# Another order of score tiles and row-maximum pieces on TensorE in the attention stage of a three-stage kernel

## The diff under test

Only TensorE's program changes. In each head, piece 1 moves from before to behind score 1, and piece 2 behind score 2; the queries' transposes come before piece 3 and piece 4 behind score 3; pieces 5 and 6 follow each other behind `turn_out`. The scores, the transposes and the products stay the same ones in the same numbers, and the other engines' programs stay as they are.

```diff
                 score(h, 0)
-                maxima(0, 2)
+                maxima(0, 1)
                 if more:
                     turn_keys(h + 1, "kc", [KT - 1])
                 score(h, 1)
+                maxima(1, 2)
+                score(h, 2)
                 maxima(2, 3)
-                score(h, 2)
-                maxima(3, 4)
                 if more2:
                     turn_queries(h + 2)
+                maxima(3, 4)
+                score(h, 3)
                 maxima(4, 5)
-                score(h, 3)
-                maxima(5, 6)
                 if h > 0:
                     turn_out(h - 1)
-                maxima(6, 7)
+                maxima(5, 7)
                 if h > 0:
                     sum_rows(h - 1)
                 maxima(7, 8)
```

## What the kernel has to compute

```python
def _attn_ref(q, k, v):
    B, H, S, D = q.shape                      # 4, 8, 1152, 64
    factor = 2
    scale = 1.0 / np.sqrt(D)
    q_pool = q.reshape(B, H, S // factor, factor, D).mean(axis=3)
    scores = scale * np.matmul(q_pool, k.transpose(0, 1, 3, 2))
    scores = scores - np.max(scores, axis=-1, keepdims=True)
    attn = np.exp(scores)
    attn = attn / (np.sum(attn, axis=-1, keepdims=True) + 1e-09)
    return np.matmul(attn, v).astype(np.float32)

def reference(**kwargs):
    ...
    attn_out = _attn_ref(**attn_kwargs)
    B, H, S, D = attn_out.shape
    x = np.ascontiguousarray(attn_out.transpose(0, 2, 1, 3)).reshape(B, S, H * D)
    x = _moe_ref(x=x, **moe_kwargs)
    return _moe2_ref(x=x, **moe2_kwargs)
```

## Baseline

| | before |
|---|---|
| time, median of 3 runs | 1213.53 us (1211.07 to 1213.68) |
| the profiled execution's own time | 1213.53 us |
| its span | 1211.8 us |
| TensorE matmuls busy | 1146.5 us (95%) |
| VectorE busy | 662.4 us (55%) |
| ScalarE busy | 544.5 us (45%) |
| GpSimd busy | 508.0 us (42%) |
| granted TensorE clock, mean | 0.985 |

### Its profile

The page is one execution under the profiler, slowest core; times in us unless marked ns, Lnnn a source line. Parts: engine busy times, 40 slices in busy tenths (PEclk is TensorE's granted clock), DMA queues, the critical chain, the costliest instruction groups (busy, mean ns, idle before and its releaser), DMA issues. The chain is left out here.

```text
span 1211.8 us, 19536 instructions
## 1 busy us (share of the span) xinstructions
PE 1146.5 (95%) x7232; PEld 959.3 (79%) x7232; DVE 662.4 (55%) x1497; ACT 544.5 (45%) x1131; POOL 508.0 (42%) x482
## 2 busy tenths in 40 slices
PE   6999999989999999978898989889999999999998
PEld 4777777767777777767777777569898989899896
DVE  4788877867888888736656666744120212112120
ACT  4666666556666666535555656633020201111010
POOL 5788899998888888643222323210000000000000
PEclk9999999999999999989999999989999999999999
DMA  8111111221111111030000001123100101010000
GB/s 201 56 57 57 57 53 50 60 60 58 57 58 58 57 56 34 13 139 1 1 1 31 10 18 49 41 94 110 31 23 1 53 1 52 0 52 0 27 1 27
DMA packets 47559, 54.56 MB, mean 45 GB/s; under 512 B 10992, under 2 KB 29424, under 8 KB 46960
## 3 DMA queue, kind: packets, MB, share of 16 engines
q1 hardware_dynamic: 47472, 53.42, 14.3%
HBM read 43.97 MB, written 9.44 MB: 44 GB/s over the span
## 5 line engine op out<-in xcount | busy, mean ns | idle before, releaser
L545 DVE TENSOR_REDUCE part_max<-psA 128x1 f32<-128x384 f32 x480 | 258.3, 556 | 67.7 <-PE psA L331 45.4
L496 ACT ACTIVATE pT<-psA 128x576 f32<-128x576 f32 x288 | 187.4, 652 | 166.3 <-PE psA L350 157.4
L249 POOL TENSOR_TENSOR pT<-pT 128x576 f32<-128x576 f32 x160 | 229.8, 1437 | 26.3 <-ACT pT L496 4.1
L331 PE MATMUL psA<-kT,qT 128*128 128x384 f32 x480 | 174.5, 388 | 11.5 <-DVE part_max L545 11.0
L364 PE MATMUL psA<-pT,v_raw 128*64 128x288 f32 x1152 | 153.8, 412 | 0.0
L1584 ACT ACTIVATE hid_hi<-psC 128x384 fp32r<-128x384 f32 x96 | 47.2, 492 | 198.8 <-PE psC L1509 198.6
L341 PE MATMUL psA<-qT,kT 128*128 128x288 f32 x576 | 133.3, 313 | 0.4 <-ACT pT L496 0.4
L1603 DVE SCALAR_TENSOR_TENSOR hid_lo<-psC,hid_hi 128x384 fp32r<-128x384 f32 x96 | 53.5, 558 | 138.3 <-ACT hid_hi L1584 138.2
L350 PE MATMUL psA<-qTm,kT 128*128 128x288 f32 x576 | 124.0, 297 | 0.2 <-ACT qTm L482 0.2
L331 PEld LDWEIGHTS psA<-kT,qT 128*128 128x128 f32 x480 | 88.1, 193 | 40.1 <-DVE part_max L545 21.3
L364 PEld LDWEIGHTS psA<-pT,v_raw 128*64 128x64 f32 x1152 | 76.9, 136 | 53.4 <-issue 6.8
(11 more groups left out here) (158 smaller groups left out, 1934.5 us busy)
## 6 DMA issues: line engine op xcount, KB each, us to landing
k_raw<-in_k SPq DMA_DIRECT2D x32, 288.0 KB, 3.0
v_raw<-in_v SPq DMA_DIRECT2D x32, 288.0 KB, 2.8
q_raw<-in_q SPq DMA_DIRECT2D x32, 256.0 KB, 3.3
w_raw<-in_moe_w_ch SPq DMA_DIRECT2D x1, 4096.0 KB, 12.5
u_rows<-x_all SPq DMA_DIRECT2D x16, 256.0 KB, 2.0
w_raw<-in_moe_w_ch SPq DMA_DIRECT2D x16, 256.0 KB, 2.7
u_first<-u_rows SPq DMA_DIRECT2D x3, 768.0 KB, 4.6
u_second<-u_rows SPq DMA_DIRECT2D x3, 768.0 KB, 4.7
```

Source lines behind the costliest of these rows:

```text
L249: nc.gpsimd.tensor_tensor(pT[:, KT, :], pT[:, KT, :], pT[:, j, :], ALU.add).then_inc(part_summed, 1)
L331: nc.tensor.matmul(maxes[n % 2][:, 0:PIECE], qT[h % 3][:, t * P:(t + 1) * P], kT[u][:, c * PIECE:(c + 1) * PIECE], start=True, stop=True). ...
L496: nc.scalar.activation(pT[:, j, :].rearrange("p (a c) -> p a c", a=2), scores[n % 2][:, :, 0:HALF], ACT.Exp, scale=0.5 * float(D) ** -0.5) ...
L545: nc.vector.tensor_reduce(part_max[u][:, t, c:c + 1], maxes[n % 2][:, 0:PIECE], AX.X, ALU.max).then_inc(max_freed[n % 2], 1)
```

## Measured

The edit cost 0.61% of the run time.

| | before | after |
|---|---|---|
| time, median | 1213.07 us (1211.07 to 1213.68, 5 runs) | 1219.75 us (1219.05 to 1222.84, 5 runs) |
| ratio | | 1.0061, 95% interval 1.0043 to 1.0079 |
| profiled execution's own time, span | 1213.53 us, 1211.8 us | 1217.24 us, 1215.5 us |
| nine heads behind the 310 us mark, each | 15.32 us | 15.62 us |
| start of the last fold of row maxima (end of attention) | 509.55 us | 515.76 us |

The kernel became slower by 0.6%. The folds (line 551) mark the heads; between the same two of them, nine heads apart, the table of stretches shows where the time is. The first line is of before, the second of after; columns: stretch, length, then busy time and count of TensorE matmuls, weight loads, VectorE, ScalarE and GpSimd, granted clock, DMA share, GB/s.

A forecast was written before the change was run, and what follows sets the result against it. The prediction took VectorE's reductions and TensorE's matmuls, handing the attention loop to each other, as the bound; 0.45 to 0.5 us of idling over 31 heads, about +14 us, gave 1227.0 us, range 1218.0 to 1231.0 us.

The forecast's parts named there:

- VectorE and TensorE hand the loop to each other, and piece 7 is where the delay passes: In a head's 15.30 us loop, delaying the first six reductions delays piece 7, then the values products and loop length.
- VectorE idles 0.32 us in front of piece 1 and 0.13 to 0.19 us in front of piece 2: After the change, pieces 1 and 2 each follow another score, too late for VectorE, which needs 0.60 us a piece.
- The idling adds up to 0.45 to 0.5 us a head: VectorE's idling before pieces 1 and 2 lengthens each head by 0.45 to 0.5 us; from piece 3 VectorE is fed.
- Merging pieces 5 and 6 gains nothing, as each waits for its bank: On TensorE, putting pieces 5 and 6 together was to gain nothing, since each waits for its bank anyway.
- 31 heads pay: The loss per head was counted for the 31 heads that have maxima, about +14 us in all.
- The way to the other side: Rival: piece 7's start held by TensorE's own order, so heads start exponentials 0.13 us sooner, 1209.5 us; chance of faster 0.05.

## Looking back

### Why the prediction was right in direction and range, and where its sum was off

The main cause of the measured slowdown (1213.07 to 1219.75 us, ratio 1.0061) is that the change brings the sixth row-maximum piece of a head, piece 5, later to VectorE. Piece 5 and piece 7 share a bank, so piece 7 waits for piece 5's reduction, and the fifth score, piece 8 and the values products stand behind piece 7 in TensorE's order. Counted from piece 0, piece 5 starts after 3.28 us instead of 3.06, its reduction starts 0.46 instead of 0.38 us after that, and piece 7 starts 0.30 us later, which is what a head grows by, 15.32 to 15.62 us. The later start is TensorE's own order: the transposes of the output now stand in front of piece 5. What shows it: with only piece 5 moved, and everything else as before, a head took 15.66 us and the kernel 1.0054 times its time; and with reductions cut to 16 of 384 columns the two orders were only 0.11 us a head apart, not 0.30.

Point by point:

- **VectorE and TensorE hand the loop to each other, and piece 7 is where the delay passes: right.** Piece 7 started 0.05 us after piece 5's reduction in both kernels. With halved reductions and the order of before, piece 7 started after 3.89 instead of 4.05 us, set by TensorE's own work, and a head fell from 15.32 to 14.84 us (the rest of that, 0.32 us, came off behind piece 7).
- **VectorE idles 0.32 us in front of piece 1 and 0.13 to 0.19 us in front of piece 2: right as sizes** (0.34 and 0.16 us in the profile).
- **The idling adds up to 0.45 to 0.5 us a head: the step that failed.** A head lost 0.30 us, and not by this way. The forecast took the first nine reductions for an unbroken run that sets the pace at 0.60 us a piece, because the timeline had merged them into one row of 5.38 us. Taken singly, they started 0.48 us apart where their data was ready, and before the change VectorE idled 0.16 us in front of piece 3 and 0.15 us in front of piece 5, waiting for TensorE. Piece 5 waited for VectorE in neither kernel: its bank had been free for 0.31 us before the change and 0.20 us after it, and in the new order it started 3.28 us behind piece 0 with reductions of 0.56, 0.36 and 0.17 us alike. So the early idling never reached piece 5. The 0.30 us are 0.22 us by which TensorE brings piece 5 later and 0.08 us by which its reduction starts later behind that (VectorE finished piece 4 only then as well, but with halved reductions, where it had been idle for 0.14 us, the reduction started as late). With pieces 0 and 1 together as before and only piece 5 late, there was no early idling, and the loss was larger, 0.34 us.
- **An idle VectorE can cost time all the same.** With the order of before and only piece 1 moved behind score 1, so that pieces 1 and 2 follow each other there, piece 3 had to wait for piece 1's reduction. It started 0.09 us later by that, the matmul behind it another 0.09 us, and a head took 15.51 us, 0.19 us more.
- **Merging pieces 5 and 6 gains nothing, as each waits for its bank: incomplete.** It loses, because it puts piece 5 behind the output's transposes: 0.24 us of start and 0.08 us until the reduction starts, with nothing else moved. Undoing this alone in the new order didn't help (15.59 us a head), because piece 4, behind score 3, then kept VectorE busy. So the late place of piece 5 alone costs 0.34 us, the other moves without it 0.27 us, and both together 0.30 us: they don't add up.
- **31 heads pay: the second wrong term.** In seven heads GpSimd, busy 94% of the time with the experts' weights and the sums of exponentials, sets the pace; 103.04 us for six of them before, 102.78 after. 24 heads pay, 0.28 us each. That is 6.75 us, less 0.9 us in the seven, plus 0.35 us that was there ahead of the changed loop: 6.2 us in the profile, against 6.7 us between the medians.
- **The way to the other side (piece 7 held by TensorE's own order, so that each head gains 0.13 us): false in this kernel**, but nearly true once the reductions are short: over 16 columns, piece 7 started 3.86 us behind piece 0 by TensorE's own work in the order of before.

The predicted 1227.0 us erred by both terms, 0.45 to 0.5 instead of 0.28 us a head and 31 instead of 24 heads. The direction was partly luck: the forecast had the place where a delay passes right, but the delay that it counted didn't get there, and one that it put at nothing did. The range held because it reached down to 1218.0 us.

The later stages, which the change doesn't touch, took 2.5 us less in the profiled execution after. In them TensorE was granted the lower of its two clock levels, 1.2 GHz, for 24 us of its work, against 31 us before; the mean granted clock of the whole was 0.989 against 0.985. Other executions of the kernel before that had 0.989 too took 1210.65 to 1210.96 us, 6.3 to 6.6 us less than the 1217.24 us of this one. Why the clock differs between executions isn't shown.

### What to carry to other kernels

With two banks in turn, write down for each piece the round trip from its matmul over its reader to the piece two further on (here 0.38 + 0.56 + 0.05 = 0.99 us) and count the work that the in-order engine has between the two; a piece may move only as long as that work covers it. Read gaps from single rows, since a merged row of nine can hide gaps of 0.15 us, and with them which engine waits for which. Idling that a change adds to one engine costs only where another waits for what that engine does next. And multiply a loss per iteration only by the iterations in which that wait ends last.

### What the runs showed of the hardware

- A reduction of fp32 columns from PSUM took 0.17 to 0.18 us for 16 columns, 0.36 us for 192 and 0.56 us for 384: about 1.04 ns a column on top of some 0.16 us. The Trainium skill, page "VectorE: DVE Perf Modes", section on the TRN2 errata, gives a fixed 120 cycles plus one per element at 0.96 GHz for PSUM sources, by which an estimate is 142, 325 and 525 ns. The slope agrees; the measured times are some 33 ns longer.
- From the start of a piece's matmul to the start of its reduction passed 0.37 to 0.38 us where VectorE was waiting and a score or another piece stood in front, but 0.46 us where the output's transposes stood in front (VectorE had idled 0.49 us there, so it was not busy). With halved reductions in the new order, where VectorE had idled too, it was 0.45 us for piece 3 behind the queries' transposes (0.19 us idle) and 0.48 us for piece 7 behind the row sums (0.14 us idle). How the additional 0.08 to 0.10 us comes about was not tried.
- Behind a piece that had waited for its bank, TensorE's next matmul started 0.28 us later (piece 7, 349.23 and 349.51 us before the change; piece 3 with piece 1 moved alone), behind the same piece 3 without a wait 0.19 us later. So a wait cost about 0.1 us more than its own length. How that comes about was not tried.
- Reductions that had their data ready could start less than their own duration apart: two of 0.56 us stood 0.48 us apart, at 345.55 and 346.03 us.
